# An attention and MLP kernel: two normalised tiles ahead of the first product, and six products whose result is not used

## The edit

Tiles 0 and 1 stay at steps 8 and 9, with no attention work of TensorE between them, and the first product follows at step 10. Scores of half pair 5 move from step 8 to 11, burst 0 from 10 to 12, and half pair 4's transposes from step 9 to 11. All later steps of attention come three to five steps later by number, units from 8 on come three later, and units 2 to 6 by one, so these stand nearer the first product. Half pair 5 leaves `y_ps` for `s_ps`. The first weight is scaled at step 3 instead of 4. At step 8 TensorE runs six products of the mask with itself into a free bank.

```diff
-U0 = 14
-EARLY = (10, 11, 12, 14, 16, 18)
+U0 = 17
+EARLY = (10, 11, 13, 15, 17, 19, 21, 23)
...
-SCORE_STEP = [0, 1, 2, 3, 7, 8, 10, 11, 13, 14, 15, 16, 18, 19, 20, 21] + list(range(23, 55, 2))
-BURST_STEP = [10, 12, 17, 22, 30, 38, 46, 54]
+SCORE_STEP = [0, 1, 2, 3, 7, 11, 13, 14, 16, 17, 18, 19, 21, 22, 23, 24] + list(range(26, 58, 2))
+BURST_STEP = [12, 15, 20, 25, 33, 41, 49, 57]
...
-TRANSPOSED_AT = {score_step(a) + 2: a for a in range(PAIRS)}
-VALUES_AT = {score_step(a) + 3: a for a in range(PAIRS)}
+TRANSPOSED_AT = {score_step(a) + 2 + 2 * (a == 4): a for a in range(PAIRS)}
+VALUES_AT = {score_step(a) + 3 + 2 * (a == 4): a for a in range(PAIRS)}
...
-LN_STEP = [8, 9, 16, 17, 27, 28, 31, 33, 43, 44, 47, 49, 59, 60, 61, 63, G_STATS + 4]
+LN_STEP = [8, 9, 20, 21, 30, 31, 36, 38, 46, 47, 52, 54, 62, 63, 64, 66, G_STATS + 4]
...
-    return int(a in (1, 3, 5))
+    return int(a in (1, 3))
...
-W_STEP = ([4, 8, 9, 11, 13, 14, 16, 17] + [U0 + 47 + 2 * j for j in range(8)]
+W_STEP = ([3, 8, 9, 11, 13, 15, 17, 19] + [U0 + 47 + 2 * j for j in range(8)]
...
+            def warm_from_mask(n):
+
+                pe.wait_ge(mask_in, 16)
+                pe.wait_ge(bias_ok, 4 * (LAST_Y_SCORE + 1))
+                for _ in range(n):
+                    mm(yb[1], maskb[:, 0, :], maskb[:, :, :].rearrange("p a b -> p (a b)"), True, True)
+
...
             for s in range(END):
                 if s == 2:
                     pe.wait_ge(ident_in, 16)
+                if s == 8:
+                    warm_from_mask(6)
                 if s in SCORES_AT:
                     scores(SCORES_AT[s])
```

## The computation

```python
def reference(**kwargs):
    attn_out = _attn_ref(**attn_kwargs)          # B=4, H=8, 512 local + 32 global rows, D=64
    B, H, S, D = attn_out.shape
    x = np.ascontiguousarray(attn_out.transpose(0, 2, 1, 3)).reshape(B, S, H * D)
    x = _moe_ref(x=x, **moe_kwargs)
    return _moe2_ref(x=x, **moe2_kwargs)
# _attn_ref: global rows attend to everything, local rows to the global rows and to
#            local rows at most 32 away; softmax, then times the values
# _moe_ref:  xn = (x - mean) / sqrt(var + 1e-6) * g_ln
#            return x + relu(xn @ w_ch1) @ w_ch2           # 512 -> 2048 -> 512
# _moe2_ref: h = relu(x @ w_in)                            # 512 -> 1024
#            return (h * sigmoid(conv3(h, conv_w))) @ w_out
```

## The kernel as it stood

| what | value |
|---|---|
| time, median of 3 runs | 710.07 us (707.78 to 710.37) |
| profiled execution, its own time | 710.98 us |
| its span | 709.2 us |
| PE busy | 687.1 us (97%) |
| DVE busy | 305.3 us (43%) |
| ACT busy | 234.5 us (33%) |
| POOL busy | 140.0 us (20%) |
| chain that ended last, share of PE | 91% |

### Its profile

How to read it: one execution, slowest core, us unless ns; L and a number is a source line. 1 busy time by engine, 2 the same in 40 slices (tenths; PEclk the granted TensorE clock), 3 DMA queues, 4 the chain that set the end, 5 groups by cost and what they waited for, 6 DMA issues and landing times.

```text
span 709.2 us, 14255 instructions
## 1 busy us (share of the span) xinstructions
PE 687.1 (97%) x5913; PEld 592.0 (83%) x5914; DVE 305.3 (43%) x803; ACT 234.5 (33%) x514; POOL 140.0 (20%) x98
## 2 busy tenths in 40 slices
PE   6698999999999999999999999999999999999997
PEld 3376788788778899999999988888889999999997
DVE  3647535443544343211222222131276666666663
ACT  4366543434343233321232211111043334333333
POOL 0434300000000014221324310202022222222222
PEclk9699999999999999999999999999999999999999
DMA  8679845445411236417147853335423113031011
GB/s 314 241 255 381 289 173 178 139 152 179 172 61 33 92 79 193 130 60 223 59 123 208 245 137 96 112 132 181 128 90 119 63 35 119 1 104 48 1 50 52
DMA packets 86081, 96.60 MB, mean 136 GB/s; under 512 B 12032, under 2 KB 66560, under 8 KB 86016
## 3 DMA queue, kind: packets, MB, share of 16 engines
q1 hardware_dynamic: 84928, 92.68, 40.2%
q10 hardware_dynamic: 1088, 3.00, 1.2%
HBM read 66.04 MB, written 29.62 MB: 135 GB/s over the span
## 4 chain that ended last, share of the span: by engine, by line
PE 91%; DVE 3%; issue 2%; ACT 2%; DMA 1%; SPq 1%; POOL 0%; ACTq 0%; DVEq 0%
PE u_ps L655 39%; PE y_ps L655 27%; PE s_ps L655 16%; PE t_ps L703 5%; PE o_ps L655 3%; DMA two<-in_kq 1%; ACT e_sb L1075 1%; DVE ln_n L971 1%; DVE m_sb L884 1%; DVE conv_h L1013 0%; POOL hb L1252 0%; DVE bst L945 0%; DVE x_loc L926 0%; DVE gated L1020 0%; SPq L480 0%
## 5 line engine op out<-in xcount | busy, mean ns | idle before, releaser
L996 DVE SCALAR_TENSOR_TENSOR hb<-u_ps,hb 128x384 fp32r<-128x384 f32 (+1 forms) x48 | 28.9, 602 | 177.1 <-ACT hb L1143 177.1
L655 PE MATMUL u_ps<-xc,w_hi 128*128 128x438 f32 x320 | 89.8, 362 | 0.0
L655 PE MATMUL u_ps<-xn,w_hi 128*128 128x256 f32 x448 | 86.3, 290 | 0.0
L1143 ACT ACTIVATE hb<-u_ps 128x384 fp32r<-128x384 f32 (+1 forms) x48 | 25.3, 527 | 176.6 <-PE u_ps L655 176.6
L1013 DVE SCALAR_TENSOR_TENSOR conv_h<-relu_h,conv_sb,conv_h 128x436 f32<-128x436 f32 x80 | 82.2, 1028 | 2.8
L1252 POOL TENSOR_TENSOR hb<-gated,hb 128x436 fp32r<-128x436 f32 x40 | 48.0, 1201 | 155.8 <-ACT hb L1173 155.8
L1228 POOL TENSOR_TENSOR w_lo<-w_raw,w_hi 128x1024 fp32r<-128x1024 f32 x22 | 52.5, 2384 | 123.9 <-ACT w_hi L1133 123.8
L655 PEld LDWEIGHTS u_ps<-xn,w_hi 128*128 128x128 f32 x448 | 71.7, 193 | 5.6 <-issue 2.9
L655 PE MATMUL u_ps<-xb,w_hi 128*128 128x384 f32 (+1 forms) x256 | 72.2, 363 | 0.0
L655 PE MATMUL u_ps<-xn,w_lo 128*128 128x256 f32 x224 | 63.6, 284 | 0.0
L655 PEld LDWEIGHTS u_ps<-xc,w_hi 128*128 128x128 f32 x320 | 60.3, 189 | 3.2
(11 more groups left out here) (104 smaller groups left out, 1258.6 us busy)
## 6 DMA issues: line engine op xcount, KB each, us to landing
vv<-in_vx SPq DMA_DIRECT2D x12, 1040.0 KB, 7.7
w_raw<-in_wall SPq DMA_DIRECT2D x18, 512.0 KB, 3.6
y_parts<-yT SPq DMA_DIRECT2D x16, 512.0 KB, 3.9
two<-in_kq SPq DMA_DIRECT2D x12, 656.0 KB, 5.2
xn_parts<-xn SPq DMA_DIRECT2D x14, 512.0 KB, 3.7
xb<-xn_parts SPq DMA_DIRECT2D x14, 512.0 KB, 6.4
y_first<-y_sb SPq DMA_DIRECT2D x17, 256.0 KB, 3.6
yl<-y_first SPq DMA_DIRECT2D x17, 256.0 KB, 4.3
```

The costliest lines, as they stand in the source:

```text
L655: return nc.tensor.matmul(out, lhsT, rhs, start=start, stop=stop)
L996: v.scalar_tensor_tensor(out=lo, in0=u_ps[n % 2][:, 0:width], scalar=0.0, in1=hi.bitcast(f32), op0=ALU.max, op1=ALU.subtract).then_inc(hlo ...
L1143: nc.scalar.activation(h_parts(n)[0], u_ps[n % 2][:, 0:width], ACT.Relu).then_inc(hhi_ok, 1)
```

## A guess before measuring

TensorE, busy 97%, bounds the kernel. Of 11.2 us lost ahead of the first product, 5.2 us are won if the clock stays up, 1.6 if it falls; about 4 us was taken, giving 706.0 us, range 702.5 to 709.5.

## Timing with the edit

Run time went down by 0.68%.

The changed kernel takes 705.21 us (median of 10, 703.24 to 707.43) against 710.33 us (median of 10, 707.78 to 711.43) before: ratio 0.9932, 95% interval 0.9918 to 0.9945, or 4.8 us by the ratio. Measured once more later, beside the last experiment, it had a ratio of 0.9962 (0.9942 to 0.9982), or 2.7 us; the profiled execution of that repeat was a disturbed one of 1706 us and is left out. So the change wins by both measurements, but how much is open: the two intervals barely meet, at 0.9942 to 0.9945, and the two values are 4.8 and 2.7 us. The profiled execution shown here took 707.43 us, among the slowest of the ten; its span is 705.6 us against 709.2 before.

A forecast was written before the change was run, and what follows sets the result against it.

The forecast's parts named there:

- the reordered work: Work on TensorE that is merely moved to another place in the order; claimed to win nothing.
- nearly every later unit follows the one before it without a gap: TensorE, busy 97% of the span; so only time lost ahead of the first product, 11.2 us, can be won.
- the win around the first product: TensorE's loss of 11.2 us ahead of the first product; about 4 us won, between 5.2 and 1.6.
- the case in which the clock falls: Clock at 0.50 from 25 us: transposes lose 1.1 us, first units some 2.5 us more, only 1.6 us won.
- The start of the first product: On TensorE near 28 us, when tile 1's copy and subtraction end, after another wait of 1.3 us.
- rows ready near 25.5 us: Rows of the first two tiles, still ready only then because VectorE's statistics and scaling barely move.
- Tile 1's wait of 1.35 us for tile 0's subtraction: In tile 1's transposes on TensorE; claimed to go, since the two tiles now lie in different banks.
- the six products might hold the clock: They fall into TensorE's 4.7 us wait from near 20.8 us; if the clock stays up, 5.2 us are won.
- The way to the other side: Clock falls, half pair 6's scores wait for burst 0, later units for GpSimd's low weights: two or three us, about 711.

The follow-up runs named there:

- the last experiment: The changed kernel with units 2 to 7 put back to their earlier steps among the steps of attention; ratio 0.9961 (0.9947 to 0.9975) against the kernel before.

## Review

### Why the prediction was right in its sum and not in its parts

The main cause of the measured outcome is that two stretches became shorter, not one. Behind half pair 16's scores the kernel went from 187.3 to 185.3 us, since the transposes of tiles 6 and 10 no longer follow the transposes of a burst (the global rows of four heads) straight into the one bank, where TensorE waited 0.83 and 0.82 us for ScalarE's copy; these two waits are 1.65 us of the 2.0. With tiles 6, 7, 10 and 11 alone moved in the kernel before, the ratio was 0.9980 (0.9969 to 0.9992), 1.4 us, and that stretch 185.3 us; with these tiles alone put back in the changed kernel the waits were back and the stretch was 187.2 us. Around the first product, from half pair 4's scores to half pair 16's, 73.15 us became 71.22: between 20 and 40 us TensorE stood idle 4.0 us in place of 6.2, and the low clock lasted 6.8 us in place of 13.7. Both profiles with the old order ahead of the first product had 13.7 us of low clock and took 73.15 and 73.85 us over that stretch; five with the new order had 3.4 to 6.9 us and took 69.92 to 71.96, on the mean 71.1. That is 2.4 us, and with the 2.0 us of the other stretch 4.4 us, between the 2.7 and 4.8 us of the two measurements. The shorter low clock is no luck of single profiles: over all executions behind the ratios whose clock is on record, the mean granted clock was 0.990 to 0.991 with the old order and 0.993 to 0.995 with the new. With the low level at half, that is by estimate 13 to 15 us of low clock in the whole span against 8 to 10. What a shorter low clock is worth in time was not tried by itself.

- The forecast was 706.0 us, 4 us won; measured were 705.21 us in the first measurement, and 2.7 us won in the repeat. The direction and the size are right, but the size is right by luck: too much was put on the first product and nothing on the reordered work, and the two errors cancel.
- The step that failed: that nearly every later unit follows the one before it without a gap, so that all is won ahead of the first product and reordered work wins nothing. Reordered work won 2.0 us of the 3.6 between the two profiled spans. Two of the few gaps of the later part, at 132.7 and 203.1 us, were in the trace of before, and the table of `LN_STEP` moved just the tiles that made them. With those tiles put back in the changed kernel the rest of the change had a ratio of 0.9986 (0.9968 to 1.0004), 1.0 us.
- The term that was mis-sized: the win around the first product, put at 4 us between 5.2 and 1.6. The profiles show about 2.4, nearer the case in which the clock falls. It fell in the wait of 1.54 us between the transposes and the first product, later than that case had it (26.7 against 25 us), and was back at 33.5 us; by stretches, TensorE lost between 20 and 40 us 4.0 us idle, 1.5 us on the six products whose result is not used, and 2.9 us by the clock (half of the 2.4 us between 27.6 and 30 us, and 0.35 of the next 5 us), 8.4 in all against 11.2 before (6.2 idle and 5.0 by the clock).
- The start of the first product was put near 28 us, by rows ready near 25.5 us and two transposes at the full clock; it was 27.60 us, with the rows ready near 24.9 us. The rows came earlier because the first weight is scaled one step sooner: GpSimd's power for the deviations started at 23.20 in place of 24.21 us, as it no longer waits behind that weight's low part.
- Tile 1's wait of 1.35 us for tile 0's subtraction went, as forecast. With both tiles in one bank it came back with 1.49 us, the first product came 2.0 us later behind the first transposes, and the ratio to the kernel before was 0.9981 (0.9966 to 0.9995).
- That the six products might hold the clock was a hope that the runs do not pay: without them the ratio was 0.9956 (0.9941 to 0.9971), as good as with them, and the low clock lasted 6.8 us as well. In the changed kernel's profile the two tiles' transposes took 0.65 and 0.62 us, against 1.01 and 1.06 without the six products; but with the six products there and only units 2 to 7 of the first MLP put back, they took 1.01 and 1.06 us too.
- The way to the other side, later waits for burst 0 and for low weights, did not come: TensorE's waits from 40 to 92 us sum to 3.2 us after and 3.0 before.
- What stays open is the worth of the part around the first product. By times it is 1.0 us (0.3 lost to 2.3 won), by single profiles 1.9 and 3.2 us. The low clock was shortened with tiles 6, 7, 10 and 11 put back as with the whole change (mean granted clock 0.994 in both, 0.990 before), and yet the time fell by only 1.0 us; why is not shown. How long the low clock lasts differs from execution to execution.

### What to carry to other kernels

When steps are renumbered, every table that moves has to be read for what it moves apart or together, also far from where the change is aimed: here two pairs of transposes that shared a bank, some 100 and 170 us behind the first product, were worth 1.4 us by times (0.6 to 2.2), and with them put back the rest of the change won 1.0 us (0.3 lost to 2.3 won). Measure between points where both kernels have done the same work; an earlier first product alone says nothing, for 8 us earlier were 2 us won in these profiles. The filler products won nothing that the times show: even where the clock stayed up over the wait that they fill, it fell in the next wait, before the dense work started. And one profile of each kernel is not enough to say what a filler does to the clock.

### What the runs showed that was not expected

The low clock does not last a fixed time. With the same instructions ahead of it, it lasted 6.8 us in the changed kernel and 3.4 us in the one with only tiles 6, 7, 10 and 11 put back, both between 20 and 40 us. The Trainium skill, "TensorE: Matmul & The Clock Gate", section "What's actually happening", says that the number of matmuls that run at the low clock varies from run to run of the same kernel. The traces agree: with the same instructions up to there, the changed kernel's granted clock was 0.70 between 10 and 15 us in the profiled execution, where that of the kernel before was 1.00. Executions of one and the same kernel spread over 4 us, and their mean granted clock goes with it: in the first measurement of the changed kernel, the three at 0.997 took 703.2 to 704.8 us, the three at 0.993 took 705.8 to 707.4.

TensorE can stand still with nothing to wait for that the profile shows. In the kernel before it stopped for 3.22 us in the middle of half pair 5's scores, 24 of 32 products done, and in the kernel before with only tiles 6, 7, 10 and 11 moved at the same product, again for 3.22 us; the DMA share was over 1.0 there. In the changed kernel TensorE waits for the rows at that time and no such stop is seen. In the kernel before, the stop did not hold up the first tile's transposes, which then still waited 0.45 us for their rows. What it is was not tried.
